# A mixture-of-experts stage on one core: weights in eleven 16 KB blocks, the next pair's first layer moved ahead, and one bank for all second layers

## The chip, the cores and the metric

The kernel runs on one core of a Trainium2 chip. The metric is the device time of one execution in microseconds (us). Lower is better.

## What is computed

Three stages follow one another, all in float32.

```python
def _attn_ref(q, k, v, proj):              # q, k, v: 2 x 8 heads x 768 x 64
    mask = q_bucket[:, :, :, None] == k_bucket[:, :, None, :]   # buckets: signs of q @ proj, k @ proj
    scores = np.where(mask, scale * np.matmul(q, k.transpose(0, 1, 3, 2)), -1000000000.0)
    return np.matmul(softmax(scores), v)
...
def _moe_ref(x, phi, w1, w2):              # x: 1536 x 512; 8 experts, 4 slots each, F = 1024
    logits = x @ phi
    slot_input = softmax_over_tokens(logits).T @ x
    for e in range(E):
        h = np.maximum(slot_input[e] @ w1[e], 0.0)      # w1[e]: 512 x 1024
        slot_out[e] = h @ w2[e]                         # w2[e]: 1024 x 512
    return softmax_over_slots(logits) @ slot_out
...
def _moe2_ref(x, w_in, w_out):             # w_in: 512 x 2048, w_out: 2048 x 512
    h = x @ w_in
    g = h * np.tanh(softplus(h))
    return g @ w_out
```

(The two softmaxes are written here as functions; the reference spells them out.)

## The kernel before, in words

Every engine has a program of its own, written out by hand in order, and the programs meet at semaphores. No scheduler moves anything.

The first stage, attention, runs over 16 heads with 6 query tiles each. PE (the matmul engine) makes scores, turns the exponentials and weighs the values. Meanwhile the queue of SP issues the loads and the copies that spread the operands of the heads (`op`). Between them it issues the first expert weights. One matrix `w1[e]` or `w2[e]` is 2 MB, or 16 KB in each of the 128 partitions.

The second stage has a short part that makes the routing weights and the slot inputs `si_t`, and then a loop over `ep`, the four pairs of experts. For a pair PE multiplies the slot inputs by both `w1` (32 matmuls of 512 columns, semaphore `hid_done`). ACT applies the ReLU into `hid`. PE turns `hid` (L1138, `hidt_done`), and DVE copies it into `hid_t` (L844, `hidt_copied`). PE multiplies by both `w2` (32 matmuls, `so_done`), turns a part of the token shares (L1156, three of the four pairs), and with four small matmuls against `sel_e` turns the pair's outputs `so_part`. All this is in order, pair after pair. Three pairs of shares are packed by DVE into `c_pack`.

After the loop the fourth pair's result is copied into `so_t` (L855). Since the input of the third stage is a product with `so_t`, the kernel first forms a small matrix from `so_t` and `w_in`: `m_shares(n)` for n = 0 to 3 multiplies by 512 columns of `w_in`, `make_m(n)` sums the pieces, ACT cuts a high part (`m_hi`) and DVE packs high and low (`m_pack`, L870).

The third stage, `feed_forward`, runs over three blocks of 512 tokens, and in each over 8 units of 256 hidden features. A unit is: `hidden` on PE; exponential on ACT (`fe`, L660); `cap` (L876), `fu` (L884) and `fv` (L887) on DVE; logarithm and exponential on ACT (`fr`); `g` on DVE (L895); `g_hi` on ACT; `g_lo` on POOL (L540); and `output` on PE three units later, 24 matmuls. `w_out` is used in two parts, high and low. POOL makes the four quarters of the high part `wo_hi` (L530, 2048 elements in each partition), DVE the four quarters of the low part `wo_lo` (L861, function `cut_w_out`). Quarter 0 of `wo_lo` is made right behind the copy into `so_t`, the other three inside the first block of tokens.

Loads go through SP's one queue, in program order; a wait holds all that stands behind it. In sbuf, `w1` has five places and `w2` four, and `w_in` has a place of its own of 32 KB per partition. A place is loaded again when the matmuls that read it are done (`hid_done` for `w1`, `so_done` for `w2`).

Of the kernel before, what the change touches and what calls it, by code (L numbers as in the profile page):

```python
# [5 lines left out]
P = 128  # L6
# [14 lines left out]
def build_program(nc, q, k, v, proj, phi, w1, w2, w_in, w_out, out):  # L21
# [56 lines left out]
    with ctx:  # L78
# [18 lines left out]
        def sem(name):  # L97
# [9 lines left out]
        sel_e = sb("sel_e", [P, 2, SPE])  # L107
# [8 lines left out]
        w_in_sb = sb("w_in_sb", [P, C, F2])  # L116
        e_at = [top[0] - 4 * C * F2]

        att_at = top[0]

        W1, SLOT = 4 * C * F, 4 * (C * F + FC * DM)
        ring_at = (nc.sbuf_usable_end - 2 * SLOT) // 32 * 32
        early_at = [ring_at]

        rows_const = sb("rows_const", [P, 4, S], at=early_at)
        qn = [sb(f"qn{n}", [P, T, 2, D], at=early_at if n else None) for n in range(2)]
        kn = [sb(f"kn{n}", [P, T, 2, D], at=early_at if n else None) for n in range(2)]
        qk_t = sb("qk_t", [P, 2, S])

        cuts = sb("cuts", [P, 4, S], F32R)  # L130
# [4 lines left out]
        op = [sb(f"op{n}", [P, 4, S], F32R, at=None if n == 1 else e_at) for n in range(PLACES)]  # L135
        bit = sb("bit", [P, HS], F32R)
        vn = [sb(f"vn{n}", [P, 2, T, D]) for n in range(2)]
        probs = [sb(f"probs{n}", [P, S], at=e_at if n < 2 else None) for n in range(3)]

        turned = [sb(f"turned{n}", [P, T, S]) for n in range(2)]  # L140

        first_qk = [t[:, 0, :].rearrange("p (h t d) -> p h t d", h=2, t=T) for t in turned]
# [19 lines left out]
        hid_t = [sb(f"hid_t{n}", [P, 4, 4, SPE], at=s_at) for n in range(2)]  # L162
        so_part = [sb(f"so_part{n}", [P, DM], at=s_at) for n in range(2)]
# [3 lines left out]
        m_at = [fourth_at + W1]  # L167
        late_at = m_at[0]
# [24 lines left out]
        d_fit = sb("d_fit", [P, 2], at=m_at)
        d_scale = sb("d_scale", [P, 1], at=m_at)
        neg_top = sb("neg_top", [1, NS], at=m_at)
        fit_row = sb("fit_row", [1, P], at=m_at)
        assert m_at[0] <= third_at - W1, (m_at[0] - third_at + W1)
        ex_at = [late_at + W1]
        c_pack = sb("c_pack", [P, TOK], F32R, at=ex_at)
        assert ex_at[0] <= late_at + 4 * C * TOK  # L200
        m_hi = sb("m_hi", [P, F2], F32R, at=(mh_at := [fourth_at]))
        m_pack = sb("m_pack", [P, F2], F32R, at=mh_at)

# [1058 lines left out]
```

## Time and profile before

| what | value |
|---|---|
| three runs | 510.93, 512.37, 513.05 us, median 512.37 |
| profiled execution, first to last instruction | 507.9 us |
| part of the three runs' median outside that span | 4.5 us (512.37 - 507.9) |
| mean granted clock of PE | 0.970 |
| PE busy | 455.4 us (90%) |
| DVE, ACT, POOL busy | 304.6, 305.3, 124.7 us |
| attention ends, routing begins | about 259.6 us |
| loop over the pairs | 277.8 to 330.3 us |
| first block of 512 tokens of the third stage | 335.2 to 403.7 us |

No time other than its span is recorded for the profiled execution itself, so the 4.5 us compare it with the median of other executions. The page of the profile has one row of tenths for each engine over 40 slices of 12.7 us. PE is busy all through attention (the first 20 slices), less so in the next seven, and busy again to the end. Busy shares of PE mean that matmuls are in the pipeline, not that they run at the full clock; the row PEclk shows that.

### The profile page before, as it was taken

To read this page: it belongs to the slowest core of one execution; us is meant where nothing else is said; L and a number is where in the kernel's file an instruction comes from. 1 tells how busy PE (TensorE), PEld (TensorE's weight loads), DVE (VectorE), ACT (ScalarE), POOL (GpSimd) and SP (SyncE) were. 2 spreads that over 40 slices of the span, in tenths; PEclk is the share of its full clock that TensorE was granted. 3 is DMA by queue.
4 is the path that set the end of the run, shared out by engine and by line. 5 is a ranking of instruction groups with operands and counts; after the bars stand their busy time and mean duration, and the time that the engine had idled before them with its cause. 6 is when DMAs were issued, how large, how long until landed. Compare 5 with 4: busy or idle time off the path is not lost.

```text
span 507.9 us, 7328 instructions
## 1 busy us (share of the span) xinstructions
PE 455.4 (90%) x2655; PEld 307.4 (61%) x2655; DVE 304.6 (60%) x503; ACT 305.3 (60%) x465; POOL 124.7 (25%) x83
## 2 busy tenths in 40 slices
PE   4589999999999999999987987576988799989995
PEld 3456666666666666666553232125866688868884
DVE  5255556555565655555455211089999978897841
ACT  3378787887878788787731010066637836675650
POOL 2050403030030304000000000154334635545560
PEclk9699999999999999999999998797999999999999
DMA  9896857597478973686049999910000200010002
GB/s 199 166 195 139 195 126 156 136 358 170 102 159 258 288 149 74 145 292 246 0 160 419 346 394 396 388 50 2 0 0 1 83 1 0 0 45 37 0 1 83
DMA packets 49328, 75.67 MB, mean 149 GB/s; under 512 B 24752, under 2 KB 27696, under 8 KB 48688
## 3 DMA queue, kind: packets, MB, share of 16 engines
q1 hardware_dynamic: 48792, 73.85, 49.5%
q10 hardware_dynamic: 504, 1.39, 1.2%
q8 instruction: 20, 0.33, 0.3%
q14 instruction: 12, 0.10, 0.1%
HBM read 51.45 MB, written 3.15 MB: 107 GB/s over the span
## 4 chain that ended last, share of the span: by engine, by line
PE 71%; DVE 12%; DMA 6%; ACT 5%; issue 4%; ACTq 1%; DVEq 0%
PE unit L319 29%; PE o_acc L319 23%; PE unit L1008 14%; DMA w<-in_moe_w 5%; DVE g L895 3%; DVE fe L876 2%; DVE fu L884 2%; PE o_acc L974 2%; ACT fr L674 1%; PE o_acc L1036 1%; PE unit L1079 1%; ACT fr L676 1%; DVE nmax L747 1%; DVE wo_lo L861 1%; DMA turned<-in_q 1%
## 5 line engine op out<-in xcount | busy, mean ns | idle before, releaser
L747 DVE TENSOR_REDUCE nmax<-unit 128x1 f32<-128x768 f32 x96 | 91.8, 956 | 89.7 <-PE unit L319 89.0
L575 ACT ACTIVATE probs<-unit,shift,keep 128x768 f32<-128x768 f32 x96 | 95.6, 996 | 52.5 <-DVE shift L750 52.5
L319 PE MATMUL unit<-op 128*128 128x512 f32 (+1 forms) x384 | 93.7, 367 | 4.1 <-DMA op<-bit 4.1
L540 POOL TENSOR_TENSOR g_lo<-g,g_hi 128x1024 fp32r<-128x1024 f32 x24 | 72.4, 3018 | 84.7 <-ACT g_hi L667 84.7
L1008 PEld LDWEIGHTS unit<-ident,probs 128*128 128x128 f32 x576 | 63.6, 142 | 38.5 <-ACT probs L575 23.0
L1008 PE MATMUL unit<-ident,probs 128*128 128x128 f32 x576 | 83.0, 281 | 4.3 <-ACT probs L575 4.0
L584 ACT COPY turned<-unit 128x768 f32<-128x768 f32 x96 | 76.6, 798 | 0.8 <-PE unit L1008 0.8
L319 PE MATMUL o_acc<-turned,vn 128*64 128x384 f32 x384 | 72.1, 498 | 0.0
L319 PEld LDWEIGHTS unit<-op 128*128 128x128 f32 x384 | 60.1, 195 | 13.5 <-issue 8.7
L895 DVE TENSOR_TENSOR g<-fv,fr 128x1024 f32<-128x1024 f32 x24 | 43.3, 1805 | 4.4 <-ACT fr L676 4.2
L319 PE MATMUL unit<-wo_hi,g_hi 128*128 128x512 f32 x96 | 39.2, 408 | 7.2 <-DVE stage L927 4.6
L493 POOL TENSOR_SCALAR cuts<-qk_t 128x768 fp32r<-128x768 f32 x14 | 11.6, 835 | 138.2 <-ACT qk_t L567 107.1
L660 ACT ACTIVATE fe<-unit 128x1024 f32<-128x1024 f32 x24 | 24.5, 1024 | 30.1 <-PE unit L319 30.1
L319 PEld LDWEIGHTS o_acc<-turned,vn 128*64 128x64 f32 x384 | 23.4, 136 | 29.2 <-issue 29.2
L530 POOL TENSOR_SCALAR wo_hi<-wo_raw 128x2048 fp32r<-128x2048 f32 x4 | 8.1, 2034 | 124.2 <-PE unit L319 122.7
L319 PE MATMUL unit<-wo_lo,g_hi 128*128 128x512 f32 x96 | 38.5, 401 | 0.0
L319 PE MATMUL o_acc<-wo_hi,g_hi 128*128 128x512 f32 x96 | 38.5, 401 | 0.0
L319 PE MATMUL o_acc<-wo_lo,g_hi 128*128 128x512 f32 x96 | 38.2, 397 | 0.0
L667 ACT CAST g_hi<-g 128x1024 fp32r<-128x1024 f32 x24 | 25.2, 1048 | 21.0 <-DVE g L895 19.4
L884 DVE SCALAR_TENSOR_TENSOR fu<-fe 128x1024 f32<-128x1024 f32 x24 | 31.4, 1310 | 0.9
L876 DVE TENSOR_SCALAR fe<-fe 128x1024 f32<-128x1024 f32 x24 | 23.8, 991 | 11.5 <-ACT fe L660 11.4
L319 PE MATMUL unit<-wo_hi,g_lo 128*128 128x512 f32 x96 | 30.1, 395 | 0.0
(139 smaller groups left out, 585.2 us busy)
## 6 DMA issues: line engine op xcount, KB each, us to landing
w<-in_moe_w SPq DMA_DIRECT2D x16, 2048.0 KB, 14.6
op<-cuts SPq DMA_DIRECT2D x31, 384.0 KB
op<-cuts SPq DMA_DIRECT2D x31, 192.0 KB
w_in_sb<-in_moe_w_in SPq DMA_DIRECT2D x1, 4096.0 KB, 17.9
wo_raw<-in_moe_w_out SPq DMA_DIRECT2D x2, 2048.0 KB, 19.9
vn<-in_v SPq DMA_DIRECT2D x8, 384.0 KB, 3.2
out_x<-stage SPq DMA_DIRECT2D x12, 256.0 KB, 2.2
qn<-in_q SPq DMA_DIRECT2D x14, 192.0 KB, 4.5
```

Source lines behind the costliest of these rows:

```text
L319: return nc.tensor.matmul(out_, lhsT, rhs, start=start, stop=stop, skip_group_check=True)
L493: gp.tensor_scalar(cuts[:, 2 * x, :], qk_t[:, x, :], 1.0, 0.0, ALU.mult, ALU.add).then_inc(hi_done, 1)
L540: gp.tensor_tensor(g_lo[n % 2][:, :], g[n % 2][:, :], g_hi[n % 2][:, :].bitcast(F32), ALU.subtract).then_inc(g_lo_done, 1)
L575: sc.activation(probs[i % 3][:, :], unit("S", i)[:, 0:S], ACT.Exp, bias=shift[:, g % 4, t:t + 1], scale=keep[:, g % 4, t:t + 1], accum_out ...
L584: sc.copy(turned[g % 2][:, :, t * P:(t + 1) * P], unit("P", i)[:, 0:S].rearrange("p (k q) -> p k q", q=P)).then_inc(p_by_act, 1)
L660: sc.activation(fe[n % 2][:, :], h_psum(n % 2), ACT.Exp).then_inc(e_done, 1)
L667: sc.copy(g_hi[n % 2][:, :], g[n % 2][:, :]).then_inc(g_hi_done, 1)
L747: ve.tensor_reduce(nm, unit("S", i)[:, 0:S], AX.X, ALU.max, negate=True).then_inc(max_done, 1)
L876: ve.tensor_scalar(fe[n % 2][:, :], fe[n % 2][:, :], MISH_TOP, 0.0, ALU.min, ALU.add).then_inc(e_capped, 1)
L884: ve.scalar_tensor_tensor(out=fu[n % 2][:, :], in0=fe[n % 2][:, :], scalar=2.0, in1=fe[n % 2][:, :], op0=ALU.add, op1=ALU.mult).then_inc(u ...
L895: ve.tensor_tensor(g[n % 2][:, :], fv[n % 2][:, :], fr[n % 2][:, :], ALU.mult).then_inc(g_done, 1)
L1008: ins = nc.tensor.transpose(u[:, f], probs[i % 3][:, f], ident[:, :])
```

## The change

1. Sbuf is laid out anew. What attention needs is put together such that eleven blocks of 16 KB per partition fall free one after another: eight at the top (`blocks` 0 to 7) and three at the bottom under the buffers that attention needs last (8 to 10). Each `w1[e]` and `w2[e]` has a fixed block (`W1_BLOCK`, `W2_BLOCK`), `w_in` takes blocks 6 and 7, the raw `w_out` blocks 8 and 9.
2. SP's queue has another order of loads and waits (below). By the end of attention six `w1` and four `w2` are issued, where before it was four and four. `w_in` is no longer loaded at the end of attention but behind the last `w2`, in four pieces of 1 MB each. `w_out` also comes in four pieces of 1 MB, each with its own semaphore.
3. PE does `first_layer(ep + 1)` ahead of `turn_hidden(ep)` and `second_layer(ep)`.
4. `hid_t` has 16 columns for each group, four for each pair of experts, and POOL sets all of it to zero beforehand. The second layers of all pairs so add up in one bank, and `so_part` is copied and turned once instead of four times. DVE makes four selection matrices instead of one (3 more small reductions).
5. Quarter 0 of `wo_lo` is made by DVE behind `cap` and `products` of the first unit, and no longer behind the copy into `so_t`. POOL starts its quarters after `so_done` 3 and as each piece of `w_out` lands.

```diff
-        w1_sb = [sb(f"w1_{n}", [P, C, F], at=[a]) for n, a in enumerate(
-            (ring_at, ring_at + SLOT, att_at, fourth_at, late_at))]
...
+        blocks = [ring_at + 3 * BLOCK + n * BLOCK for n in range(5)] + [ring_at + n * BLOCK for n in range(3)]
+        blocks += [late_at, late_at + BLOCK, late_at + 2 * BLOCK]
+        W1_BLOCK, W1_NTH = (0, 2, 4, 5, 8, 9, 2, 1), (1, 1, 1, 1, 1, 1, 2, 2)
+        W2_BLOCK, W2_NTH = (1, 3, 6, 7, 10, 0, 3, 4), (1, 1, 1, 1, 1, 2, 2, 2)
...
+                if n == 6:
+                    load_w1(2)
...
-            load_w1(2)
+            load_w1(3)
             sp.wait_ge(keys_done, T * (G - 2))
-            load_w1(3)
             load_w2(2)
-
-            sp.wait_ge(normed, G)
+            sp.wait_ge(keys_done, T * (G - 1))
             load_w2(3)
...
+            for n in range(4):
+                cols = slice(512 * n, 512 * (n + 1))
+                sp.dma_start(w_in_sb[:, :, cols], w_in.rearrange("(c p) f -> p c f", p=P)[:, :, cols]
+                             ).then_inc(w_in_in[n], 16)
+            sp.wait_ge(hid_done, 3)
+            for n in range(4):
+                sp.dma_start(wo_raw[n // 2][:, 4 * (n % 2):4 * (n % 2) + 4, :],
+                             w_out.rearrange("(h c p) n -> p h c n", p=P, h=4)[:, n, :, :]).then_inc(wo_in[n], 16)
...
-            pool.wait_ge(so_done, E // 2)
+            pool.wait_ge(si_done, 1)
+            for ep in range(E // 2):
+                gp.memset(hid_t[ep][:, :, :, :, :], 0.0).then_inc(hid_clear, 1)
+
+            pool.wait_ge(so_done, 3)
             for n in range(4):
-                if n % 2 == 0:
-                    pool.wait_ge(wo_in[n // 2], 16)
+                pool.wait_ge(wo_in[n], 16)
...
-            link(ve.memset(banks[5], 0.0))
...
-            cut_w_out(0)
...
                     products(*at)
+                if first(j) and u == 0:
+                    cut_w_out(0)
...
+                        ins = mm(banks[4][32 * gi:32 * gi + NS // 2, :],
+                                 hid_t[ep][:, j, gi, :, :].rearrange("p e s -> p (e s)"),
+                                 w2_sb[e][:, (gi % 2) * 4 + j, :], ep == 0 and j == 0, ep == E // 2 - 1 and j == 3)
                 ins.then_inc(so_done, 1)
+
+            first_layer(0)
+            for ep in range(E // 2):
+                if ep + 1 < E // 2:
+                    first_layer(ep + 1)
+                turn_hidden(ep)
                 if ep < TOK // 512:
...
+                    turn_shares(ep)
+                second_layer(ep)
+            pe.wait_ge(so_copied, 1)
...
+                pe.wait_ge(w_in_in[n], 16)
```

The queue of SP from the end of attention to the last load, before. The first number behind `w_` is the place of `w1` (0 to 4), and for `w2` the places 0 to 3 are written 101 to 104.

```order
L416 DMA w_3_104<-in_moe_w 128x8x512 [waits normed]
L441 DMA w_in_sb<-in_moe_w_in 128x4x2048
L412 DMA w_4_100<-in_moe_w 128x4x1024 [waits logits_done]
L412 DMA w_0_96<-in_moe_w 128x4x1024 [waits hid_done]
L416 DMA w_0_101<-in_moe_w 128x8x512 [waits so_done]
L416 DMA w_1_102<-in_moe_w 128x8x512 [waits so_done]
L412 DMA w_1_97<-in_moe_w 128x4x1024 [waits hid_done]
L412 DMA w_3_99<-in_moe_w 128x4x1024 [waits hid_done]
L416 DMA w_2_103<-in_moe_w 128x8x512 [waits so_done]
L416 DMA w_3_104<-in_moe_w 128x8x512 [waits so_done]
L452 DMA wo_raw_124<-in_moe_w_out 128x8x512 [waits so_done]
L452 DMA wo_raw_125<-in_moe_w_out 128x8x512
```

And now, from the same point. Here the first number is the expert; L424 loads `w1`, L428 `w2`.

```order
L424 DMA w_4_100<-in_moe_w 128x4x1024 [waits p_turned,keys_done]
L424 DMA w_5_101<-in_moe_w 128x4x1024 [waits pv_done]
L428 DMA w_4_108<-in_moe_w 128x8x512 [waits logits_done]
L428 DMA w_5_109<-in_moe_w 128x8x512 [waits hid_done]
L424 DMA w_6_102<-in_moe_w 128x4x1024
L424 DMA w_7_103<-in_moe_w 128x4x1024 [waits so_done]
L428 DMA w_6_110<-in_moe_w 128x8x512
L428 DMA w_7_111<-in_moe_w 128x8x512 [waits hid_done]
L473 DMA w_in_sb<-in_moe_w_in 128x4x512 [waits so_done]
L473 DMA w_in_sb<-in_moe_w_in 128x4x512 x3
L477 DMA wo_raw_132<-in_moe_w_out 128x4x512 [waits hid_done]
L477 DMA wo_raw_132<-in_moe_w_out 128x4x512
```

The two halves of `w_in` moved from the front of the row to behind the last `w2`, and the two more `w1` came to its front.

PE at the end of the first pair's first layer, before: the turning of `hid` comes at once.

```order
L319 MATMUL unit<-w_1_97,si_t 4x512 x2
L1138 MATMUL unit<-ident,hid_89 128x128 [waits relu_done]
L1138 MATMUL unit<-ident,hid_89 128x128 x3
L319 MATMUL unit<-w_0_101,hid_t_91 4x512 [waits w2_in1,w2_in0,hidt_copied]
L319 MATMUL unit<-w_0_101,hid_t_91 4x512
```

And now: the second pair's first layer stands between them.

```order
L331 MATMUL unit<-w_2_98,si_t 4x512 [waits block_in5,block_in4]
L331 MATMUL unit<-w_2_98,si_t 4x512
L331 MATMUL unit<-w_3_99,si_t 4x512 x2
L331 MATMUL unit<-w_2_98,si_t 4x512 x2
L331 MATMUL unit<-w_3_99,si_t 4x512 x2
L331 MATMUL unit<-w_2_98,si_t 4x512 x2
L331 MATMUL unit<-w_3_99,si_t 4x512 x2
L331 MATMUL unit<-w_2_98,si_t 4x512 x2
L331 MATMUL unit<-w_3_99,si_t 4x512 x2
L1178 MATMUL unit<-ident,hid_88 128x128 [waits relu_done]
L1178 MATMUL unit<-ident,hid_88 128x128 x3
```

DVE between the loop and the first units of the third stage, before: quarter 0 of `wo_lo` stands ahead of the first `m_pack`.

```order
L855 COPY so_t<-o_acc 128x128 [waits sot_done]
L861 TENSOR_TENSOR wo_lo_126<-wo_raw_124,wo_hi 128x2048 [waits wo_hi_cut]
L870 SCALAR_TENSOR_TENSOR m_pack<-m_hi,neg_lo_m,unit 128x512 [waits mhi_copied] x2
L876 TENSOR_SCALAR fe_129<-fe_129 128x1024 [waits e_done]
L884 SCALAR_TENSOR_TENSOR fu_131<-fe_129 128x1024 [waits e_capped]
L887 TENSOR_TENSOR fv_135<-fu_131,unit 128x1024 [waits u_done]
L870 SCALAR_TENSOR_TENSOR m_pack<-m_hi,neg_lo_m,o_acc 128x512 [waits mhi_copied]
L876 TENSOR_SCALAR fe_130<-fe_130 128x1024 [waits e_done]
```

And now: it stands behind the first `fv` and ahead of the third `m_pack`.

```order
L887 COPY so_t<-o_acc 128x128 [waits sot_done]
L900 SCALAR_TENSOR_TENSOR m_pack<-m_hi,neg_lo_m,unit 128x512 [waits mhi_copied] x2
L906 TENSOR_SCALAR fe_138<-fe_138 128x1024 [waits e_done]
L914 SCALAR_TENSOR_TENSOR fu_140<-fe_138 128x1024 [waits e_capped]
L917 TENSOR_TENSOR fv_144<-fu_140,unit 128x1024 [waits u_done]
L893 TENSOR_TENSOR wo_lo_134<-wo_raw_132,wo_hi_136 128x2048 [waits wo_hi_cut]
L900 SCALAR_TENSOR_TENSOR m_pack<-m_hi,neg_lo_m,o_acc 128x512 [waits mhi_copied]
L906 TENSOR_SCALAR fe_139<-fe_139 128x1024 [waits e_done]
```

## Rows read from the trace of the kernel before

**Rows 1.** The page: load of the DMA engines and PE's granted clock, 40 slices.

```profile
PEclk9699999999999999999999998797999999999999
...
DMA  9896857597478973686049999910000200010002
```

**Rows 2.** The chain that ended last, end of the loop: start us, us, what.

```profile
298.42 24.47 DMA w<-in_moe_w
323.02 5.52 PE unit L319 x32
...
330.64 2.98 PE unit L319 x18
```

**Rows 3.** Stretches: us, busy of PE, PEld, DVE, ACT, POOL, PEclk, DMA share, GB/s.

```profile
263.00:281.00 18.00, 13.83 (x127) 6.51 (x125) 11.38 (x27) 3.77 (x9) 0.00 (x0) 1.00 1.02 412
...
299.00:311.00 12.00, 9.59 (x82) 3.35 (x81) 2.13 (x4) 1.19 (x2) 0.00 (x0) 1.00 1.03 407
311.00:317.00 6.00, 4.82 (x32) 1.07 (x32) 0.00 (x0) 0.00 (x0) 0.00 (x0) 0.72 1.04 387
317.00:323.00 6.00, 1.15 (x12) 0.43 (x5) 0.23 (x1) 0.60 (x1) 0.00 (x0) 0.75 1.05 387
```

**Rows 4.** Timeline of PE in the loop: start us, us, operation, [idle before].

```profile
277.82 3.62 PE L319 MATMUL unit<-w,si_t 128*4 128x512 f32 x32 [0.69 <-ACT si_t L637]
...
288.44 3.62 PE L319 MATMUL unit<-w,si_t 128*4 128x512 f32 x32
...
312.18 5.31 PE L319 MATMUL unit<-w,si_t 128*4 128x512 f32 x32 [2.44 <-DMA w<-in_moe_w]
```

**Rows 5.** Timeline: routing's idle PE, the turning of `hid`, the shares.

```profile
270.23 0.55 PE L1092 MATMUL o_acc<-ident,dT 128*128 128x128 f32 x3 [1.45 <-ACT dT L629]
...
282.16 0.66 PE L1138 MATMUL unit<-ident,hid 128*128 128x128 f32 x4 [0.72 <-ACT hid L640]
...
286.68 0.66 PE L1156 MATMUL o_acc<-ident,cn 128*128 128x128 f32 x4
```

**Rows 6.** DMA to landing, the load of `w1` issued alone at 158.3 us.

```profile
DMA to landing us min/median/max: 8.3/8.3/8.3
```

**Rows 7.** Timeline of DVE, start of the third stage.

```profile
330.55 3.96 DVE L861 TENSOR_TENSOR wo_lo<-wo_raw,wo_hi 128x2048 fp32r<-128x2048 f32 x1
...
337.26 1.43 DVE L876 TENSOR_SCALAR fe<-fe 128x1024 f32<-128x1024 f32 x1 [0.18 <-ACT fe L660]
338.72 1.23 DVE L884 SCALAR_TENSOR_TENSOR fu<-fe 128x1024 f32<-128x1024 f32 x1
339.98 1.22 DVE L887 TENSOR_TENSOR fv<-fu,unit 128x1024 f32<-128x1024 f32 x1
...
341.78 0.69 DVE L876 TENSOR_SCALAR fe<-fe 128x1024 f32<-128x1024 f32 x1
...
364.79 2.29 DVE L861 TENSOR_TENSOR wo_lo<-wo_raw,wo_hi 128x2048 fp32r<-128x2048 f32 x1
366.99 2.91 DVE L876 TENSOR_SCALAR fe<-fe 128x1024 f32<-128x1024 f32 x1
```

**Rows 8.** Timeline of POOL: cuts of `w_out`, and `g_lo`.

```profile
328.61 3.76 POOL L530 TENSOR_SCALAR wo_hi<-wo_raw 128x2048 fp32r<-128x2048 f32 x2 [122.74 <-PE unit L319]
333.84 4.30 POOL L530 TENSOR_SCALAR wo_hi<-wo_raw 128x2048 fp32r<-128x2048 f32 x2 [1.46 <-DMA wo_raw<-in_moe_w_out]
...
366.04 3.31 POOL L540 TENSOR_TENSOR g_lo<-g,g_hi 128x1024 fp32r<-128x1024 f32 x1 [5.36 <-ACT g_hi L667]
```

**Rows 9.** Timeline of PE: its restart in the third stage.

```profile
347.01 1.22 PE L319 MATMUL unit<-c_pack,m_pack 128*128 128x512 f32 x2 [4.96 <-DVE fv L887]
...
350.59 0.45 PE L319 MATMUL o_acc<-wo_hi,g_hi 128*128 128x512 f32 x1
```

**Rows 10.** Stretches of 18 us and, in attention, 24 us, columns as above.

```profile
353.00:371.00 18.00, 18.00 (x79) 14.58 (x78) 17.86 (x12) 9.45 (x10) 5.93 (x3) 1.00 0.00 1
...
191.00:215.00 24.00, 24.00 (x160) 16.02 (x160) 13.40 (x34) 19.22 (x35) 5.76 (x5) 1.00 0.48 108
```

More of the change, by code:

```diff
@@ L115, in build_program @@
         x_nat = sb("x_nat", [P, 2 * B, T, HALF])
[L116 to L130, printed above, removed]
+        BLOCK = 4 * C * F
+        assert BLOCK == 4 * FC * DM == 2 * C * F2
         QA, QB, KA, KB = range(4)
         PLACES = 3
[L135 to L138, printed above, removed]
+        late_at = top[0]
+        op_last = sb("op0", [P, 4, S], F32R)
+        probs = [sb(f"probs{n}", [P, S]) for n in range(3)]
         turned = [sb(f"turned{n}", [P, T, S]) for n in range(2)]
-        first_qk = [t[:, 0, :].rearrange("p (h t d) -> p h t d", h=2, t=T) for t in turned]
+        vn_last = sb("vn1", [P, 2, T, D])
         ot = sb("ot", [P, HS])
@@ L161, in build_program @@
         hid = [sb(f"hid{n}", [P, DM], at=s_at) for n in range(2)]
[L162 to L163 removed]
+        hid_t = [sb(f"hid_t{n}", [P, 4, 4, E // 2, SPE], at=s_at) for n in range(E // 2)]
+        so_part = sb("so_part", [P, DM], at=s_at)
         c_hi = sb("c_hi", [P, TOK], F32R, at=s_at)
         assert s_at[0] <= x_at[0] + 4 * 2 * B * T * HALF
[L167 removed]
@@ L193, in build_program @@
[L193 to L202, printed above, removed]
@@ L205, in build_program @@
-        wo_raw = [sb(f"wo_raw{n}", [P, NF // 2, DM], at=[a]) for n, a in enumerate((att_at, late_at))]
-        wo_lo = [sb(f"wo_lo{n}", [P, NF // 2, DM], F32R, at=[a]) for n, a in enumerate((att_at, late_at))]
-        wo_hi = sb("wo_hi", [P, NF, DM], F32R, at=[ring_at])
+        w1_sb = [sb(f"w1_{e}", [P, C, F], at=[blocks[W1_BLOCK[e]]]) for e in range(E)]
+        w2_sb = [sb(f"w2_{e}", [P, FC, DM], at=[blocks[W2_BLOCK[e]]]) for e in range(E)]
+        w_in_sb = sb("w_in_sb", [P, C, F2], at=[blocks[6]])
@@ L208, in build_program @@
+        m_pack = sb("m_pack", [P, F2], F32R, at=m_at)
+        assert m_at[0] <= blocks[10] + BLOCK
+        wo_raw = [sb(f"wo_raw{n}", [P, NF // 2, DM], at=[blocks[8 + n]]) for n in range(2)]
+        wo_lo = [sb(f"wo_lo{n}", [P, NF // 2, DM], F32R, at=[blocks[8 + n]]) for n in range(2)]
+        wo_hi = [sb(f"wo_hi{n}", [P, NF // 2, DM], F32R, at=[blocks[(5, 0)[n]]]) for n in range(2)]
         UW = 2 * 512
-        f_at = [ring_at + SLOT]
+        f_at = [blocks[1]]
         fe = [sb(f"fe{n}", [P, UW], at=f_at) for n in range(2)]
@@ L433, in _ @@
                 sp.wait_ge(done, count)
[L434 removed]
+            load_w1(3)
             sp.wait_ge(keys_done, T * (G - 2))
[L436 removed]
             load_w2(2)
[L439 removed]
+            sp.wait_ge(keys_done, T * (G - 1))
             load_w2(3)
[L441 to L453 removed]
+            sp.wait_ge(keys_done, T * G)
+            sp.wait_ge(p_turned, T * G)
+            load_w1(4)
+            sp.wait_ge(pv_done, G - 1)
+            load_w1(5)
+            sp.wait_ge(logits_done, 1)
+            load_w2(4)
+            sp.wait_ge(hid_done, 1)
+            load_w2(5)
+            load_w1(6)
+            sp.wait_ge(so_done, 1)
+            load_w1(7)
+            load_w2(6)
+            sp.wait_ge(hid_done, 2)
+            load_w2(7)
+            sp.wait_ge(so_done, 2)
+            for n in range(4):
[6 more added lines that the diff above has]
+                             w_out.rearrange("(h c p) n -> p h c n", p=P, h=4)[:, n, :, :]).then_inc(wo_in[n], 16)
             for n in range(NT):
@@ L1216, in output @@
                         a = slice(f * 512 + o * P, f * 512 + (o + 1) * P)
-                        ins = mm(out_psum[o], g_lo[n % 2][:, a], wo_hi[:, 2 * n + f, :], False, n == NUN - 1 and f == 1)
+                        ins = mm(out_psum[o], g_lo[n % 2][:, a], wo_hi[(2 * n + f) // 8][:, (2 * n + f) % 8, :], False, n == NUN - 1 and f == 1)
                 ins.then_inc(out_done, 1)
```

171 lines of the change are left out of this document (97 added, 74 removed).

## The prediction

> **What bounds the kernel now.** I read the page first, for the row of DMA load and that of PE's clock [rows 1]. Attention fills the first 20 of the 40 slices, and the DMA load varies there. Behind it the DMA row shows a run of five nines, and where this ends the clock row falls to 7. So at the end of the expert loop the transfers are saturated and PE is slow. The chain of waits says how that ends: one load of expert weights, issued at 298.42 us, lands 24.47 us later, at 322.9. Then the last second layer runs for 5.52 us, and 2.1 us later `m_shares` begins, at 330.64 [rows 2]. The stretches confirm it: from 299 to 323 us the DMA engines are all busy at 387 to 407 GB/s, and from 317 to 323 us PE works for 1.15 us out of 6 [rows 3]. This is a queue that is fed too late, not too slow.
>
> Behind the loop the third stage takes over. In its first block of tokens DVE is busy 17.86 us of 18 and PE 18.00 of 18 [rows 10], so what delays DVE before PE's restart at 347.01 [rows 9] delays the end by as much. PE's two later blocks are not touched.
>
> **Part 1: attention.** One `w1` is issued earlier, at about 191 us, between copies for the last heads. It occupies the DMA engines for about 5.2 us. In the 24 us from there on they are busy 0.48 x 24 = 11.5 us, and PE is busy for all 24 [rows 10]; 16.7 us of 24 still leave room. Cost 0. If a copy of the last heads came late behind it, 5.2 us would be the price. The other early loads lie where before others lay.
>
> **Part 2: routing.** DVE makes 3 more tiny reductions (0.2 us each, an estimate from the size of its small steps) next to transposes that PE and ACT share, and drops one clearing. POOL's four clearings of `hid_t` start when the slot inputs are ready, and the first is wanted after two first layers, some 8 us later. I take 0, with 0.3 us as the bound.
>
> **Part 3: the loop.** PE starts at 277.82, and a layer of 32 matmuls takes 3.62 us at full clock, with the next work about 3.55 us after its start; a turning and a set of shares take 0.66 us each [rows 4, 5]. Sixteen columns for four leave the 512 streamed columns as they are, so a second layer stays at 3.62 us. That the weight load is longer I bound by 32 loads times 0.05 us = 1.6 us for a layer, if nothing hid it; no row shows that shape, so I take 0, since loads overlap. PE's program gives: first layers 0 and 1 to 285.0; turning, shares and second layer 0 to 289.9; first layer 2, turning, shares and second layer 1 to 298.3.
>
> The queue of loads: nine blocks of 2.097 MB are still to come at 281.5 us, when `hid_done` 1 lets the sixth `w2` go. Before that, the queue is empty. A load that is issued alone lands 8.3 us after its issue [rows 6], so this one lands at 289.8. Behind it one block takes 2.097 / 0.407 = 5.15 us to 2.097 / 0.387 = 5.42 us [rows 3]; the two halves of `w_out` before, from 322.9 to 333.8 us, took 5.45 each [rows 2, 8]. I take 5.35. The next `w1` lands at 295.1. The following waits for `so_done` 1, which comes at 289.9, 5.2 us before the queue runs dry, enough. So: last `w1` 300.5, `w2` of the last pair 305.8 and 311.2, pieces of `w_in` at 313.8, 316.5, 319.2 and 321.9, pieces of `w_out` at 324.6, 327.2, 329.9, 332.6.
>
> PE waits from 298.3 to 300.5 for the last `w1`, does first layer 3, turning and shares and second layer 2 to about 309, then turning 3, and waits from 309.7 to 311.2. The last `w2` is thus 11.7 us earlier than before (322.9). The clock: before, the last first layer took 5.31 us and the last second layer 5.52 instead of 3.62, at a granted clock of 0.72 to 0.75, behind 2.44 us of idle PE and a stretch of 1.15 us in 6 [rows 2, 3, 4]. In routing an idle time of 1.45 us did not lower it, it stayed at 1.00 [rows 3, 5]. The new idle times of 2.2 and 1.5 us lie between. What falls in first layer 3 is mostly taken by the wait for the last `w2`; in the last second layer a fall costs 1.9 us. As the second wait is nearest to the 1.45 us row, I take full clock: 311.2 + 3.6 + 2.1 = 316.9 us for the start of `m_shares`. That is 13.7 us earlier than 330.64. With a low clock it is 11.8. The pieces of `w_in` are wanted at 316.9, 317.8, 319.8 and 322.7 and land in time, the last ones by under 1 us: a queue that is 3% slower costs about 1 us.
>
> **Part 4: quarter 0 of `wo_lo`.** Before, this ran at 330.55 while DVE had nothing else to do. Now it stands in the middle of work that fills DVE. Alone the operation takes 2.29 us [rows 7]. But POOL's four cuts move as well. Before, they ran from 328.61 to 338.1 us (3.76 and 4.30 us for two each), mostly beside an idle DVE; now each starts when its quarter of `w_out` lands, at 324.6 to 332.6. `cap` of the first unit stands at 337.26 - 13.7 = 323.6 us, so all four fall into busy DVE.
>
> The rows show that DVE and POOL hold each other up. The same DVE operation took 3.96 us while POOL was cutting (330.55, until 332.4 and then 2.1 more), `cap` took 2.91 us instead of 0.69 while `g_lo` ran, and 1.43 until POOL's last cut ended [rows 7, 8]. Each cut of 1.9 us can delay DVE by its length. The Trainium skill, page "SBUF — State Buffer", section "SBUF: two separate sides", says the same in a sharper form: the port pair that the two share is a lock for the whole instruction, and whoever starts first keeps it. By this rule the delay is the 6.4 us worked out next; by a rule under which the two ran side by side it would be the 2.3 us of the lower bound.
>
> Worked through with those durations: `cap` 323.6 to 324.3, `fu` to 325.5, POOL cut 0 to 327.4 (DVE does `fv`, which reads psum, to 326.7, and waits), POOL cut 1 (landed 327.2) to 329.3, quarter 0 of `wo_lo` to 331.6, `m_pack`, beside it POOL cut 2 to 333.5, then `cap` of unit 1 to 334.2. Before, that `cap` ended at 342.47, which is 328.8 in the new frame: 5.4 us late. Cut 3 takes another 1.2 us or so, hidden in part behind a further `m_pack`. Sum 6.4 us. Bounds: 2.3 us, if no cut of POOL meets a waiting DVE; 2.3 + 4 x 1.9 - 0.7 = 9.2 us, if all do (0.7 is what `cap` lost before). PE waits longer before its restart, but at its restart before it was at low clock too, for 3.6 us (347.01 to 350.59, steps of 0.43 us) [rows 9], so nothing is added.
>
> **Sum.** 507.9 - 13.7 + 6.4 = 500.6 us for the span. The median of the runs shown lies 4.5 us above the profiled span; I keep this difference: 505.1 us.
>
> **Rivals.**
> - *The lock costs little* (20%): POOL's cuts fall beside `fv` and `m_pack`, which read psum. Then 2.3 to 4 us in place of 6.4, and 501 to 503 us. For it: three of the eight DVE steps there are of that kind. Against it: rows 7.
> - *The clock falls in the last pair, or the load queue is a few per cent slower* (16%): + 1.9 us, or + 1 to 3 us, 507 to 509.5 us. For it: 2.44 us of idle PE did it before.
> - *The change brings nothing measurable* (9%): the transfers are only shifted. The nine last blocks are the same number as before and end at 332.6 instead of 333.8, so if the third stage were bound by its last pieces and DVE paid the full 9.2 us, with the clock low, we would be at 507.9 - 11.8 + 9.2 + 4.5 = 509.8 or above. Against it: `w_out`'s last quarters are wanted only in units 4 to 7.
> - *Slower* (5%): the eight pieces of 1 MB each leave a part of their fixed time open. A load alone has 8.3 - 5.2 = 3.1 us beyond its transfer [rows 6]. If x of it were exposed for each piece, the first piece of `w_out` would be 5x late, and quarter 0 of `wo_lo` with it; at x = 2 us the gain of 7.3 us is used up and 2.6 us more; at 3.1 us the time is 505.1 + 15.5 = 520 us. Against it: loads of 2 MB follow each other at 407 GB/s without a gap [rows 3]. The Trainium skill, page "DMA: Bandwidth & Descriptors", section "Measured", asks for at least 1 MiB a DMA to reach 75% of the peak; the pieces are exactly of that size. As an estimate from that page, 75% of its 436 GB/s in place of the 407 measured here would put the last piece of `w_in` 2 to 3 us later.
>
> **Chances.** The forecast itself, 503 to 507 us, 50%. A change under 0.5% (2.6 us) can't be told from none here, so faster means below 509.8 us: 50 + 20 + 16 = 86%, less 1 for the edge; same 9%, slower 6%. The range from 500.5 to 509.8 us leaves out the last two rivals and little at the lower end.
>
> **What would show it.** Right: the wait of PE for expert weights is at most 2.5 us twice and `m_shares` starts near 317 us; the DMA row has a hole before 281 us; `wo_lo`'s first cut on DVE has an idle time before it that POOL's `wo_hi` ends; `cap` of unit 1 ends near 334 us; PE restarts near 340 us. Wrong: PE waiting for `w_in`, idle PE in attention that was not there, a granted clock under 1 from 300 to 317 us, or a first block of tokens longer than before by more than 9 us.

## The result, and the profile after

| | before | after |
|---|---|---|
| median of four runs each | 511.65 us | 504.88 us |
| lowest and highest | 510.25, 513.05 us | 501.84, 506.61 us |
| profiled execution, span | 507.9 us | 504.4 us |

The ratio is 0.9864 with a 95% interval of 0.9833 to 0.9894. The change makes the kernel 1.4% faster. The forecast was 505.1 us. (The median before is that of four runs; with the three that were known at the forecast it was 512.37.)

One thing has to be cleared first: the time of a run is its span plus 1.8 to 2.2 us, in each run for which both are recorded (for the profiled execution after: 506.48 and 504.4). The two profiled executions do not stand alike among the runs of their kernels. The one before, with 507.9 us, was among the shortest of its kernel: 28 later runs of it had spans of 507.3 to 512.2 us, with 509.6 as the median. The one after, with 504.4, was among its own longest: the other three had 499.7, 501.2 and 504.5, so the median is 502.8. So the two profiled spans differ by 3.5 us, the medians of the runs by 6.8; 1.7 us of this difference lie in the short execution before and 1.6 in the long one after. The places are compared below inside each execution, and what they add up to is the 3.5 us, not the 6.8.

The page of the kernel after: clock of PE, load of the DMA engines, and GB/s in 40 slices.

```profile
PEclk9699999999999999999999898877999999998999
DMA  9797956598478987686284399940000200020002
GB/s 197 158 189 156 197 130 148 115 366 174 107 160 220 318 169 241 130 259 236 73 334 167 143 406 386 385 182 1 0 0 1 83 0 1 0 80 3 0 0 83
```

The run of nines at the end of the loop is three slices long and no longer five [rows 1], with a hole (4 and 3) in front of it. The hole is the new idle time of the queue.

The chain that ended last, from the first layers to the third stage:

```profile
278.07 8.75 PE unit L331 x64
...
292.42 21.57 DMA w<-in_moe_w
...
314.12 3.66 PE unit L331 x32
...
319.90 4.63 PE unit L331 x18
```

It still leads through the last `w2`: issued at 292.42, landed at 314.0, where before it was 322.9 [rows 2]. The last second layer took 3.66 us, at full clock, instead of 5.52. `m_shares` begins at 319.90 instead of 330.64: 10.7 us of gain up to here. Then the chain goes on through DVE, which loses part of it.

DVE at the start of the third stage (timeline):

```profile
328.17 2.09 DVE L906 TENSOR_SCALAR fe<-fe 128x1024 f32<-128x1024 f32 x1 [0.17 <-ACT fe L689]
...
332.69 2.73 DVE L893 TENSOR_TENSOR wo_lo<-wo_raw,wo_hi 128x2048 fp32r<-128x2048 f32 x1
335.34 0.73 DVE L900 SCALAR_TENSOR_TENSOR m_pack<-m_hi,neg_lo_m,o_acc 128x512 fp32r<-128x512 f32 x1
335.99 1.72 DVE L906 TENSOR_SCALAR fe<-fe 128x1024 f32<-128x1024 f32 x1
337.64 2.90 DVE L925 TENSOR_TENSOR g<-fv,fr 128x1024 f32<-128x1024 f32 x1
```

And POOL's cuts in the same timeline:

```profile
327.81 1.90 POOL L558 TENSOR_SCALAR wo_hi<-wo_raw 128x2048 fp32r<-128x2048 f32 x1 [51.29 <-DMA wo_raw<-in_moe_w_out]
330.44 9.02 POOL L558 TENSOR_SCALAR wo_hi<-wo_raw 128x2048 fp32r<-128x2048 f32 x3 [0.74 <-DMA wo_raw<-in_moe_w_out]
```

`cap` takes 2.09 and 1.72 us instead of 0.69, `g` 2.90 instead of 1.2, and three cuts on POOL that take 1.9 us each alone take 9.02 us together. Each holds up the other, as in [rows 7, 8]. `wo_lo` took 2.73 us, and no idle time stands before it.

PE at the same places (timeline):

```profile
303.28 5.15 PE L331 MATMUL unit<-w,si_t 128*4 128x512 f32 x32 [3.87 <-DMA w<-in_moe_w]
...
319.90 3.54 PE L331 MATMUL unit<-w_in_sb,so_t 128*32 128x512 f32 x16 [0.38 <-DVE so_t L887]
...
343.64 1.22 PE L331 MATMUL unit<-c_pack,m_pack 128*128 128x512 f32 x2 [10.02 <-DVE fv L917]
```

PE restarts at 343.64 instead of 347.01 [rows 9]. Of the 10.7 us, 3.4 are left, and the end of the span keeps 3.5. From `m_shares` to the restart it was 16.4 us before and is 23.7 now, 7.4 more: 1.5 us for a PE at a lower clock in `m_shares` (to the first `m_pack` 5.3 us instead of 3.8), and 5.9 us of DVE.

The stretches around it show the clock (columns as in [rows 3]). PE was at 1.00 from 263 to 275 us, and fell in the first layers, behind the idle times of routing:

```profile
269.00:275.00 6.00, 4.34 (x38) 1.78 (x35) 2.93 (x10) 1.35 (x4) 0.00 (x0) 1.00 0.72 256
275.00:281.00 6.00, 4.37 (x32) 1.63 (x32) 4.69 (x10) 0.68 (x2) 1.07 (x4) 0.84 0.25 96
281.00:287.00 6.00, 6.00 (x50) 1.45 (x43) 0.00 (x0) 0.72 (x2) 0.00 (x0) 0.87 0.30 104
```

The levels are 1.2 and 2.4 GHz, so 0.84 is a mixture of both. The first of the two first layers so took 5.3 us instead of 3.6, `hid_done` 1 came at 283.4 instead of the 281.5 of the forecast, and the queue of loads started 1.9 us later.

### The profile page after: what moved, and what is told of

It is laid out like the page before. It is cut to its first block, busy times and chain, and to the rows that moved or that the text cites. A ratio compares the mean times of both kernels' runs of the same rounds, so it can differ in the third digit from the quotient of the medians.

```text
span 504.4 us, 7297 instructions
## 1 busy us (share of the span) xinstructions
PE 451.3 (89%) x2631; PEld 306.6 (61%) x2631; DVE 306.8 (61%) x505; ACT 303.4 (60%) x462; POOL 128.5 (25%) x87
## 4 chain that ended last, share of the span: by engine, by line
PE 71%; DVE 13%; DMA 6%; issue 4%; ACT 4%; ACTq 1%; DVEq 0%
PE unit L331 29%; PE o_acc L331 23%; PE unit L1040 14%; DMA w<-in_moe_w 4%; DVE g L925 3%; DVE fe L906 3%; DVE fu L914 2%; PE o_acc L1006 2%; ACT fr L703 1%; PE o_acc L1068 1%; DVE wo_lo L893 1%; PE unit L1111 1%; ACT fr L705 1%; DVE nmax L776 1%; DMA turned<-in_q 1%
## 5 line engine op out<-in xcount | busy, mean ns | idle before, releaser
L925 DVE TENSOR_TENSOR g<-fv,fr 128x1024 f32<-128x1024 f32 x24 | 45.0, 1874 | 4.2 <-ACT fr L705 4.2
L906 DVE TENSOR_SCALAR fe<-fe 128x1024 f32<-128x1024 f32 x24 | 25.5, 1061 | 11.8 <-ACT fe L689 11.8
L917 DVE TENSOR_TENSOR fv<-fu,unit 128x1024 f32<-128x1024 f32 x24 | 29.3, 1221 | 0.8
## 6 DMA issues: line engine op xcount, KB each, us to landing
w<-in_moe_w SPq DMA_DIRECT2D x16, 2048.0 KB, 10.7
```

The lines of the kernel that those rows point to most:

```text
L906: ve.tensor_scalar(fe[n % 2][:, :], fe[n % 2][:, :], MISH_TOP, 0.0, ALU.min, ALU.add).then_inc(e_capped, 1)
L917: ve.tensor_tensor(fv[n % 2][:, :], fu[n % 2][:, :], h_psum(n % 2), ALU.mult).then_inc(v_done, 1)
L925: ve.tensor_tensor(g[n % 2][:, :], fv[n % 2][:, :], fr[n % 2][:, :], ALU.mult).then_inc(g_done, 1)
```

## The experiments

Two theories were set against each other at each point: that the loop is set by the queue of loads, which starts at `hid_done` 1, or by PE's order; and that DVE's loss is the meeting with POOL, or the added operation itself. All kernels but `before_cut_late` are the changed one with an edit, and the diffs below show its main lines. The ratios are to the kernel before; the changed kernel's own is 0.9864.

### old_order: PE's order put back

```diff
-            first_layer(0)
             for ep in range(E // 2):
-                if ep + 1 < E // 2:
-                    first_layer(ep + 1)
+                first_layer(ep)
                 turn_hidden(ep)
```

> The changed kernel, but with PE's first layer of each pair back in its old place, right ahead of the turning of the same pair. Theory Q (the loop's end is set by the queue of loads, which starts at hid_done 1): the last second layer still waits for the last w2, m_shares begins within 1.5 us of the changed kernel's 319.9 us after correction for the start of the queue, and the time stays at 505 us (ratio to the changed kernel 0.997 to 1.003). Rival O (the order of PE is what saves time): each of the pairs loses about 2 us again and the time is 508 to 511 us.

504.27 us, ratio 0.9873 (0.9817 to 0.9928): not told from the changed kernel, and the interval leaves room for 2.8 us either way. It leaves out the 508 to 511 us of the rival.

```profile
308.51 0.66 PE L1178 MATMUL unit<-ident,hid 128*128 128x128 f32 x4 [0.72 <-ACT hid L670]
312.44 6.10 PE L331 MATMUL unit<-w,hid_t 128*16 128x512 f32 x32 [3.27 <-DMA w<-in_moe_w]
```

PE comes to the last second layer at 309.2 us, and still waits 3.27 us for the last `w2`. The order of PE's work is not where most of the time came from. In this execution the first layers ran at full clock, the queue started 2 us earlier and the last `w2` landed at 312.4, 1.6 us before the changed kernel's. But behind the longer idle time the last second layer ran at a low clock (6.10 us, where it took 3.63). `m_shares` began at 320.70. That is within 1.5 us of 319.9 as it stands, but not after the correction for the start of the queue that the expectation asked for: then it is 2.8 us late, and 2.5 of these are the slow layer. So the new order does one thing here: it leaves PE 0.52 us of waiting ahead of the last second layer instead of 3.27, and the clock stayed up.

### one_load_less: a block less behind hid_done 1

This leaves out `w2` of expert 5 and uses expert 4's in its place.

```diff
-            load_w2(5)
...
-                                 w2_sb[e][:, (gi % 2) * 4 + j, :], ep == 0 ...
+                                 w2_sb[4 if e == 5 else e][:, (gi % 2) * 4 + j, :], ep == 0 ...
```

> The changed kernel with one 2 MB load less behind hid_done 1: w2 of expert 5 is left out and expert 4's is used for both. Theory Q: every load behind lands 5.3 us earlier, PE no longer waits 3.9 us ahead of the last first layer, and m_shares begins about 4 to 5 us earlier than 319.9; the time is 500.5 to 501.5 us, as PE's own work then sets the loop. Rival P (the loop is bound by PE's order and clock): less than 1 us.

500.32 us, ratio 0.9783 (0.9733 to 0.9832), 4.6 us under the changed kernel.

```profile
299.20 3.62 PE L331 MATMUL unit<-w,si_t 128*4 128x512 f32 x32
303.77 3.63 PE L331 MATMUL unit<-w,hid_t 128*16 128x512 f32 x32
310.71 3.63 PE L331 MATMUL unit<-w,hid_t 128*16 128x512 f32 x32 [2.72 <-DMA w<-in_moe_w]
...
316.49 1.92 PE L331 MATMUL unit<-w_in_sb,so_t 128*32 128x512 f32 x16 [0.38 <-DVE so_t L886]
```

The wait for the last `w1` is gone, PE runs at full clock from there on, in `m_shares` too (1.92 us instead of 3.54), and `m_shares` begins 3.4 us earlier. The queue sets the end, but two parts of the expectation missed. PE's own work does not set the loop: PE still waits 2.72 us for the last `w2`. And the loads behind land some 3.3 us earlier, not 5.3. With a block less the queue ran dry, since the next `w1` is held by `so_done` 1 (291.4 us); in the columns of [rows 3]:

```profile
290.00:292.00 2.00, 2.00 (x26) 0.44 (x18) 0.00 (x0) 0.00 (x0) 0.00 (x0) 1.00 0.07 20
```

So once `hid_done` 1 is no longer the tightest event, the next one in the queue takes over.

### no_pool_cuts: DVE without POOL's cuts beside it

The high part of `w_out` is left out: `wo_lo` is made from `wo_raw` alone and stands for both parts.

```diff
-                gp.tensor_scalar(wo_hi[n // 2][:, f, :], wo_raw[n // 2][:, f, :], 1.0, 0.0, ALU.mult, ALU.add
-                                 ).then_inc(wo_hi_cut, 1)
...
-                                 wo_hi[n // 2][:, f, :].bitcast(F32), ALU.subtract).then_inc(wo_lo_cut, 1)
+                                 wo_raw[n // 2][:, f, :], ALU.add).then_inc(wo_lo_cut, 1)
```

> The changed kernel without POOL's four cuts of w_out: DVE makes wo_lo from wo_raw alone, with the same shape and two sbuf inputs, and PE uses wo_lo in place of wo_hi, so the high part is left out of the computation. Theory L (DVE waits for POOL's cuts): the first cap takes 0.7 us instead of 2.09, the second 0.7 instead of 1.72, g 1.2 instead of 2.90, PE restarts about 4.5 us earlier than 343.6 and the time is about 500.5 us. Rival D (only the added DVE operation costs): the time changes by less than 1 us.

499.75 us, ratio 0.9758 (0.9705 to 0.9812), 5.1 us under the changed kernel.

```profile
326.88 0.69 DVE L899 TENSOR_SCALAR fe<-fe 128x1024 f32<-128x1024 f32 x1 [0.18 <-ACT fe L682]
...
330.01 2.29 DVE L886 TENSOR_TENSOR wo_lo<-wo_raw 128x2048 fp32r<-128x2048 f32 x1
...
332.87 0.69 DVE L899 TENSOR_SCALAR fe<-fe 128x1024 f32<-128x1024 f32 x1
333.47 1.22 DVE L918 TENSOR_TENSOR g<-fv,fr 128x1024 f32<-128x1024 f32 x1
```

All four operations are back at their own lengths. `m_shares` to PE's restart (320.26 to 337.79) takes 17.5 us, 6.2 less than in the changed kernel; 1.5 of this is the clock in `m_shares`, which was full here, so POOL's cuts, and DVE's wait for them, cost 4.7 us.

### before_cut_late: only the place of the cut, on the old kernel

```diff
-            cut_w_out(0)
...
                     products(*at)
+                if first(j) and u == 0:
+                    cut_w_out(0)
```

> The kernel before the change with one edit: quarter 0 of wo_lo is made behind the first products, as in the changed kernel, while all loads and POOL's cuts stay as they were. POOL's cuts are done by then. If place alone costs the operation's own length, DVE's first units grow by 2.2 us less the few tenths that cap gains, and the time is about 2 us longer than before, 513.3 us (ratio 1.002 to 1.006). Rival: the wait for ACT's results hides it and the time is unchanged.

511.87 us from ten runs, ratio 1.0011 (0.9991 to 1.0031), so less than expected and not told from no change. In its profile:

```profile
341.56 0.69 DVE L874 TENSOR_SCALAR fe<-fe 128x1024 f32<-128x1024 f32 x1 [0.18 <-ACT fe L660]
...
344.68 2.28 DVE L861 TENSOR_TENSOR wo_lo<-wo_raw,wo_hi 128x2048 fp32r<-128x2048 f32 x1
```

The cut took 2.28 us between `fv` and `m_pack`, but both `cap` took 0.69 us, where one took 1.43 before. From `m_shares` (333.29) to the restart (352.46) it is 19.2 us, 2.8 more than before, of which 1.5 is the lower clock in `m_shares` again. That leaves 1.3 us for the place, where the expectation had 2.0: of the 2.28 us go the 0.74 that `cap` gains, as POOL's cuts end before it (339.6), and 0.21 us in which DVE had been idle ahead of `g`. The 1.3 us are read from one execution, among the longest of its ten; the medians can't tell them from nothing.

### act_cuts: three high cuts on ACT

```diff
+            def cut_w_high(n):
+                act.wait_ge(wo_in[n], 16)
+                act.wait_ge(wo_hi_cut, n)
+                f = slice(4 * (n % 2), 4 * (n % 2) + 4)
+                sc.copy(wo_hi[n // 2][:, f, :], wo_raw[n // 2][:, f, :]).then_inc(wo_hi_cut, 1)
...
                     copy_high(3)
+                    cut_w_high(1)
...
+                if first(j) and u in (3, 4):
+                    cut_w_high(u - 1)
```

> The changed kernel with three of the four high cuts of w_out on ACT, which has waits of 2 to 6 us there, and only the first on POOL. If DVE's loss is the meeting with POOL, the second cap takes 0.7 us, g 1.2 us, PE restarts 3.5 to 4.5 us earlier than in the changed kernel, and the time is 501 us. Rival: ACT, now 6 us more loaded in the first block, becomes late for g_hi and fr, and the time stays at 504 to 506 us.

501.03 us, ratio 0.9814 (0.9786 to 0.9842).

```profile
331.02 1.90 ACT L716 CAST wo_hi<-wo_raw 128x2048 fp32r<-128x2048 f32 x1
334.90 1.04 ACT L694 CAST g_hi<-g 128x1024 fp32r<-128x1024 f32 x1 [1.98 <-DVE g L933]
```

And DVE beside it:

```profile
333.05 0.68 DVE L914 TENSOR_SCALAR fe<-fe 128x1024 f32<-128x1024 f32 x1
333.65 1.22 DVE L933 TENSOR_TENSOR g<-fv,fr 128x1024 f32<-128x1024 f32 x1
```

ACT makes a cut in 1.90 us, and has 1.98 us of idle time left behind the first. The restart comes at 337.97, 18.2 us behind `m_shares`, 5.6 less than in the changed kernel; about 1.6 of this is `m_shares` at full clock again. The second `cap` and `g` are back at 0.68 and 1.22 us: here a copy on ACT does not hold up DVE.

### warm: idle transposes ahead of the first layers

```diff
+            def keep_busy(k):
+                for _ in range(k):
+                    nc.tensor.transpose(banks[5][:, 0:P], ident[:, :], ident[:, :])
+
+            keep_busy(12)
             pe.wait_ge(d_exp_done, 1)
...
+            keep_busy(7)
             pe.wait_ge(si_copied, 1)
...
+            keep_busy(5)
             pe.wait_ge(sit_copied, 1)
```

> The changed kernel with 24 idle transposes of the identity into a free bank, 12, 7 and 5 of them in PE's three waits ahead of the first layers. Theory C (the low granted clock of PE in the first layers, 8.75 us for two in place of 7.1, delays hid_done 1 and with it the whole queue): the clock is 1.00 from 275 to 287 us, two first layers take 7.1 us, the queue restarts at 281.7 instead of 283.4 and the time is 1.5 to 2 us shorter, 503 us, with less spread between runs. Rival: the clock's fall there has another cause and the transposes only delay PE by 0 to 0.5 us.

502.13 us, ratio 0.9811 (0.9761 to 0.9861). The interval still overlaps that of the changed kernel, but all four runs (501.49 to 503.42) lie in the lower half of its spread or below it.

```profile
275.00:281.00 6.00, 5.86 (x52) 2.92 (x52) 4.69 (x10) 0.68 (x2) 1.06 (x4) 1.00 0.27 101
281.00:287.00 6.00, 6.00 (x60) 2.07 (x56) 1.06 (x3) 1.20 (x2) 0.00 (x0) 1.00 0.68 215
```

The clock stays at 1.00, two first layers take 7.05 us instead of 8.75, and `m_shares` begins at 318.44, 1.5 us earlier; PE's restart, at 342.16, too. This is the gain that the profile shows. PE here:

```profile
301.82 5.31 PE L331 MATMUL unit<-w,si_t 128*4 128x512 f32 x32 [4.16 <-DMA w<-in_moe_w]
...
312.66 3.63 PE L331 MATMUL unit<-w,hid_t 128*16 128x512 f32 x32 [0.35 <-DVE hid_t L876]
```

PE waits 4.16 us for the last `w1` and then runs the last first layer at a low clock, and it no longer waits for the last `w2`. So the loop's end is set by the landing of the last `w1` and a slow layer behind it; in the changed kernel the two paths are 0.52 us apart.

### one_piece: w_in by one DMA

```diff
-            for n in range(4):
-                cols = slice(512 * n, 512 * (n + 1))
-                sp.dma_start(w_in_sb[:, :, cols], w_in.rearrange("(c p) f -> p c f", p=P)[:, :, cols]
-                             ).then_inc(w_in_in[n], 16)
+            sp.dma_start(w_in_sb[:, :, :], w_in.rearrange("(c p) f -> p c f", p=P)).then_inc(w_in_in[0], 16)
```

> The changed kernel with w_in loaded by one DMA of 4 MB with one semaphore instead of four of 1 MB. Theory: the pieces matter, since w_in comes last among what m_shares needs. The first m_shares then waits for all of it, until about 324.5 us instead of 319.9, POOL's cuts of w_out collide in the same way or less, as they stay where they are: 2 to 4 us slower than the changed kernel, 507 to 509 us. Rival (the third stage waits for w_out and POOL's cuts anyway): under 1 us. Rival of the prediction (small pieces lose fixed time): faster than the changed kernel.

507.95 us from five runs, ratio 0.9922 (0.989 to 0.9954), 3.1 us over the changed kernel; the two intervals just touch.

```profile
323.96 3.64 PE L331 MATMUL unit<-w_in_sb,so_t 128*32 128x512 f32 x16 [4.03 <-DMA w_in_sb<-in_moe_w_in]
```

Without the wait for `w_in`, 0.38 us for `so_t` would be left of the 4.03, so the pieces avoid 3.7 us. A part is given back, since DVE then meets fewer of POOL's cuts: its second `cap` took 0.68 and `g` 1.21 us, and from `m_shares` to the restart it is 21.2 us instead of 23.7.

### act_warm, act_warm_more and act_all_cuts

`act_warm` is the edit of `act_cuts` with that of `warm`. `act_warm_more` adds to it, and `act_all_cuts` to this:

```diff
             def first_layer(ep):

+                if ep == 3:
+                    keep_busy(28)
...
                 pe.wait_ge(hidt_copied, ep + 1)
+                if ep == 3:
+                    keep_busy(6)
...
+            keep_busy(5)
             pe.wait_ge(so_copied, 1)
...
+            keep_busy(3)
             pe.wait_ge(sot_copied, 1)
...
+                if first(j) and u == 3:
+                    for _ in range(30):
+                        nc.tensor.transpose(banks[4][:, 0:P], ident[:, :], ident[:, :])
```

```diff
                     copy_high(2)
+                    cut_w_high(0)
                     invert(0, 0)
```

> act_cuts and warm together. If the two causes are independent, their gains of about 4 and 2.5 us against the changed kernel add up to about 498.5 us. If the earlier queue only makes DVE and POOL meet at another place, it is 500.5 us or more.

500.01 us, ratio 0.9804 (0.9765 to 0.9843): only 1.0 us under `act_cuts`, not 2.5, and with overlapping intervals. In the profiles it is 1.2 us, up to `m_shares` (318.64 and 319.81) and up to the restart, near the 1.5 us that the profile of `warm` showed; the expected 2.5 us are more than that profile gives. The queue starts earlier, but the last first layer, behind a wait of 4.41 us, runs at the low clock, 5.31 us, as in `warm`.

> act_warm with idle transposes also in PE's later waits: 28 ahead of the last first layer, 6 and 8 around the last second layer, 30 ahead of the fourth hidden step. If the low granted clock at PE's restart is paid for, the last first layer takes 3.6 us instead of 5.2, m_shares 1.9 us instead of 3.5, the restart of PE in the third stage shows steps of 0.23 us instead of 0.43, and the time is 1.5 to 3 us below act_warm. Rival: what PE gains is taken by waits for the load queue and for DVE, and the time is the same or up to 1 us longer.

497.71 us, ratio 0.9744 (0.9718 to 0.9771), and four runs within 1.1 us. It is the fastest of the kernels that leave nothing out, 13.5 us below the before of its own runs (511.25).

```profile
302.26 3.62 PE L331 MATMUL unit<-w,si_t 128*4 128x512 f32 x32 [1.29 <-DMA w<-in_moe_w]
...
336.98 0.92 PE L331 MATMUL unit<-c_pack,m_pack 128*128 128x512 f32 x2 [4.21 <-DVE fv L925]
```

The last first layer is back at 3.62 us. But `m_shares` (318.83) and PE's restart (336.98) are no earlier than in `act_warm` (318.64 and 336.79): what the layer gains, PE then waits for the last `w2`. At the restart the two matmuls of the hidden step take 0.92 us instead of 1.22, and those behind them still come 0.43 us apart, so the forecast steps of 0.23 us were not reached. The profiled executions are 1.5 us apart, and most of this lies 100 us later, where no edit is. `act_warm`, `act_warm_more` and `act_all_cuts` in the same stretch:

```profile
444.00:450.00 6.00, 5.19 (x16) 4.18 (x17) 5.88 (x6) 3.67 (x4) 3.22 (x1) 0.72 0.47 175
444.00:450.00 6.00, 5.05 (x22) 4.24 (x23) 5.93 (x6) 3.82 (x4) 3.23 (x1) 1.00 0.47 175
444.00:450.00 6.00, 5.57 (x17) 4.44 (x18) 5.49 (x5) 3.29 (x4) 3.21 (x1) 0.72 0.42 156
```

A granted clock of 0.72 for 6 us is worth about 1.7 us (an estimate, 0.28 x 6), and `act_all_cuts`, with the same transposes, has it too. So the lower median of `act_warm_more` is not shown to come from the clock at the restart. The extra transposes were put in five places at once, so what each is worth was not separated.

> act_warm_more with the first high cut on ACT as well, ahead of the first logarithm, so that POOL makes none. DVE then doesn't wait 0.5 us for POOL's cut, but ACT's cut ends no earlier than POOL's did, as ACT is busy with copies until then: 0 to 0.5 us faster than 497.7 if the cut is early, up to 1 us slower if it holds up fr.

498.72 us, ratio 0.9748 (0.9724 to 0.9772): the last cut on ACT brings nothing that the intervals could show, and the median is 1.0 us higher. DVE waits 0.64 us for ACT's cut where it waited 0.54 for POOL's.

## Why the prediction was right, and where its steps were off

- **The bound.** Right: the queue of loads sets the end of the loop, before and after. `one_load_less` shows it, and `old_order` shows that PE's order is not behind it. After the change PE waits only 0.52 us for the last `w2`, so the wait for the last `w1` and the slow layer behind it weigh almost as much; in `warm` they are what ends last.
- **The loop.** The forecast gain up to `m_shares` was 13.7 us; in the profile it was 10.7. What failed is the start of the queue: the prediction took 281.5 us for `hid_done` 1, from the execution before, in which the first layer ran at full clock. Here it took 5.3 us. It had considered a low clock only for the last pair. There the last first layer fell (5.15 us, a granted clock of 0.73 from 303.3 to 309.0), which the prediction had named as a sign of being wrong, and took to be hidden by the wait for the last `w2`. The second layer ran at full clock, as taken, and the loads followed each other nearly as forecast: the first landed 8.3 us behind its issue, the others 5.2 to 5.4 us apart but for one of 6.3, so that the last `w2` came 30.6 us behind the start of the queue, against 29.7 in the forecast. PE's two waits were forecast as 2.2 and 1.5 us, and were 3.9 and 0.5: the first was longer by the queue's late start, and the last first layer was slow, which hid most of the second.
- **Costs of nothing.** Held. PE's wait in attention is the same 0.5 us, second layers with 16 columns took 3.63 us against 3.62, and the clearings of POOL took 1.07 us beside other work. DVE's small reductions took 0.78 us for four, and routing, from PE's first transpose (259.91, before 259.66) to the first layers (278.07, before 277.82), took the same 18.2 us.
- **Quarter 0 and the four cuts.** Forecast 6.4 us with bounds of 2.3 and 9.2; measured 5.9, of which `no_pool_cuts` gives 4.7 to the meeting with POOL and `before_cut_late` 1.3 to the place. The split was 4.1 and 2.3 in the forecast. The mechanism and the size of the sum were right, the places were not: the forecast had the first `cap` free (0.7 us) and DVE idle ahead of `wo_lo`, waiting for POOL. In the profile the first `cap` lost 1.4 us, `wo_lo` started at once and lost 0.4, and `g` lost 1.7, where the forecast had 1.2 us for the last cut, in part hidden. That the sum came so near is in part luck.
- **PE's restart.** The prediction said that nothing is added there. At the restart that held: the steps are 0.43 us, as before. But in the profile 1.5 us are added ahead of it, in `m_shares`, where PE ran at the low clock. This term was missing, and it is not in every execution: in the profile of `act_cuts`, with the same work up to there, `m_shares` ran at full clock. With it and the later loop the restart came at 343.64, and not near 340. `act_warm_more`, with idle transposes in five more places, is 2.3 us faster than `act_warm`; what of that comes from them stays open.
- **From the span to the time.** Span 500.6 us was forecast, and the four runs have 499.7 to 504.5, with 502.8 as the median. The 4.5 us added to it are not what lies outside the span, which is about 2 us; the other 2.4 are there because the profiled execution before was shorter than the three runs it was compared with. So 2.2 us too little in the span and 2.4 too much outside cancel. Taken as a change, 7.3 us were forecast and the medians give 6.8. But the terms (13.7 less 6.4) as measured in the profiled pair (10.7, less 5.9, less 1.5) give 3.4. The other 3.3 us of the medians are the short execution before and the long one after, and no trace of a typical pair shows which terms they belong to. The closeness of 505.1 to 504.88 is in good part luck.
- **Rivals.** The clock rival (507 to 509.5) was partly true, at other places: 1.9 us at the start of the queue and 1.5 in `m_shares`. The rival that pieces of 1 MB leave 2 to 3.1 us open each is refuted: `w_in` and `w_out` moved at 384 to 387 GB/s, the load of 2 MB ahead of them at 387, and one piece instead of four makes PE wait longer. A little is lost all the same: behind the last `w2` the four pieces of `w_in` took 11.0 us (314.0 to 325.0), the one load of `one_piece` 10.1 (313.7 to 323.8), so some 0.2 us for each piece. The Trainium skill, page "DMA: Bandwidth & Descriptors", section "Measured", asks for at least 1 MiB a DMA to reach 75% of the peak. The pieces are of this size and lose 0.9 us in 11.0 against one load here. The lock of DVE and POOL that the Trainium skill has in the page "SBUF — State Buffer", section "SBUF: two separate sides", fits these traces: 0.69 us for `cap` without POOL's cuts and 2.09 with them.
- **Not separated.** The one bank for all second layers, the new place of `w_in` in the queue and the layout were not run by themselves, so their shares of the gain are not known.

## What to carry to other kernels

When a queue of loads sets the end of a stage, look for the event that lets its first load go, and time that event: here the end of one layer on PE moved everything behind it, whereas the order in which PE did the rest made no difference that the medians show. If work is moved from idle time into a stage that fills an engine, count also what comes along on other engines and holds it up: here POOL's cuts cost DVE 4.7 us, the moved operation 1.3. Compare medians with medians, and take what lies outside the span from an execution that has both numbers. Where a profiled execution stands among the runs of its kernel can be worth as much as the change.

## What was not expected of the hardware

- The granted clock of PE falls in some executions of one kernel and not in others, at the same place: the first layer behind routing took 3.6 us in the profiles before and of `old_order`, and 5.3 us in those of the changed kernel and of `before_cut_late`, with the same idle times ahead of it (1.45, 0.95 and 0.69 us). 24 idle transposes in these waits kept it at 1.00 in the profiles of `warm`, `act_warm`, `act_warm_more` and `act_all_cuts`. In `m_shares` it is the same: its first 16 matmuls took 1.92 us in the profiles of `act_cuts` and `act_warm`, 3.54 in that of the changed kernel and 3.52 in that of `old_order`, with 0.38 us of idle time ahead in each. Why it falls in one execution and not in another stays open.
- The same happens in the middle of the third stage, at places that no edit touched: 0.72 from 444 to 450 us in the profiles of `act_warm` and `act_all_cuts`, and 1.00 in that of `act_warm_more`.
- Idle transposes and a small spread of the runs went together in two kernels (1.1 us in `act_warm_more`, 0.4 in `act_all_cuts`, against 4.8 in the changed kernel), but `one_load_less`, which has none, lay within 1.0 us. That the transposes narrow the spread is not shown.
